# Top-k attention with two expert layers: ScalarE copies the probabilities earlier in the first steps, VectorE inverts the denominators one round later

### Which function is being tuned?

```python
scores = scale * np.matmul(q, k.transpose(0, 1, 3, 2))      # (4, 8, 576, 576), head_dim 64
kth = np.partition(scores, -32, axis=-1)[..., -32:-31]
attn = softmax(np.where(scores >= kth, scores, -1e9))
x = (attn @ v) -> (2304, 512)
h = x @ w_in                                                 # (512, 2048)
x = (np.maximum(h, 0) + np.log1p(np.exp(-np.abs(h)))) @ w_out
# then: logits = x @ w_gate; each token goes through relu(x @ w1[e]) @ w2[e]
# of its best expert e and is scaled by the gate's probability
```

### What was edited?

ScalarE's copy of the transposed probabilities (`probs_out`) moves, in steps 0 to 9, from behind the exponentials to right behind the copy of the scores, ahead of the split of w_out. VectorE's reciprocal of the denominators (`reciprocals`) moves, in blocks 11 to 71, from the round r = 1 to the round r = 2 of its top-k.

```diff
@@ -1010,13 +1010,13 @@
                         for t in cuts(i - 1):
                             cut_off(i - 1, t)
                     scores_out(i + AHEAD)
+                    if late:
+                        probs_out(i - 2)
                     if wo_unit(i) is not None:
                         split_wo(wo_unit(i))
                     if now:
                         exponentials(i - 1, 0)
                         exponentials(i - 1, 1)
-                    if late:
-                        probs_out(i - 2)
                     if wi_unit(i) is not None:
                         split_wi(wi_unit(i))
                     continue
@@ -1142,7 +1142,7 @@
                     for t in range(2):
                         if r:
                             strike(n, t, r)
-                    if r == 1 and n > MLP_AT:
+                    if r == 2 and n > MLP_AT:
                         reciprocals(n - 2)
                     for t in range(2):
                         maxima(n, t, r)
```

### What does the profiler show before the change?

How to read it: one execution, slowest core, us unless ns; L and a number is a source line. 1 busy time by engine, 2 the same in 40 slices (tenths; PEclk the granted TensorE clock), 3 DMA queues, 4 the chain that set the end, 5 groups by cost and what they waited for, 6 DMA issues and landing times.

```text
span 1063.8 us, 21596 instructions
## 1 busy us (share of the span) xinstructions
PE 1001.8 (94%) x6952; PEld 831.1 (78%) x6953; DVE 817.9 (77%) x1744; ACT 740.4 (70%) x1390; POOL 713.8 (67%) x831
## 2 busy tenths in 40 slices
PE   3567999999999999999999999999999999999996
PEld 2345788788888888888888888888887788888875
DVE  6999999999999999999999999995244622222261
ACT  2888898889999999999988999998555111111140
POOL 2789899888899899899888889889352312111101
PEclk9855899999999999999999999999999999999999
DMA  9623235343325443333444332333481421111100
GB/s 321 248 86 143 89 95 193 130 134 120 116 104 185 135 153 120 109 110 120 149 159 131 133 120 82 137 120 113 146 326 70 166 90 44 49 39 39 39 20 20
DMA packets 42110, 130.46 MB, mean 123 GB/s; under 512 B 4064, under 2 KB 17376, under 8 KB 31776
## 3 DMA queue, kind: packets, MB, share of 16 engines
q1 hardware_dynamic: 38976, 119.57, 32.3%
q0 software_dynamic: 3040, 9.70, 2.8%
HBM read 111.43 MB, written 18.09 MB: 122 GB/s over the span
## 4 chain that ended last, share of the span: by engine, by line
PE 86%; DVE 5%; ACT 3%; issue 2%; DMA 1%; POOL 1%; SPq 1%; ACTq 0%; DVEq 0%; POOLq 0%
PE psum L581 9%; PE psum L548 8%; PE psum L609 8%; PE psum L563 7%; PE psum L702 6%; PE psum L704 6%; PE psum L703 6%; PE psum L610 6%; PE psum L611 6%; PE psum L628 6%; PE psum L630 6%; PE psum L629 6%; DVE top L1117 2%; DVE work L1123 2%; PE psum L734 2%
## 5 line engine op out<-in xcount | busy, mean ns | idle before, releaser
L1117 DVE MAX8 top<-work 128x8 f32<-128x576 f32 x432 | 304.4, 747 | 0.0
L1123 DVE MATCH_REPLACE8 work<-top,work 128x576 f32<-128x576 f32 x288 | 211.9, 744 | 0.0
L609 PE MATMUL psum<-x_parts,wi_hi 128*128 128x256 f32 x576 | 171.2, 297 | 0.0
L610 PE MATMUL psum<-x_parts,wi_hi 128*128 128x256 f32 x576 | 163.1, 283 | 0.0
L611 PE MATMUL psum<-x_parts,wi_lo 128*128 128x256 f32 x576 | 163.1, 283 | 0.0
L1492 POOL TENSOR_SCALAR pr<-sc,top 128x576 f32<-128x576 f32 x64 | 142.7, 2229 | 6.4
L581 PE MATMUL psum<-prT,vtok 128*64 128x128 f32 (+3 forms) x1600 | 116.1, 285 | 13.1 <-ACT prT L881 13.1
L581 PEld LDWEIGHTS psum<-prT,vtok 128*64 128x64 f32 (+1 forms) x1600 | 84.7, 143 | 52.6 <-issue 42.3
L548 PE MATMUL psum<-kT,qT 64*128 64x64 f32 (+3 forms) x640 | 116.5, 482 | 9.5 <-ACT sc L853 8.8
L1597 POOL DMA_INDIRECT out<-ys,dst_now x19 | 19.3, 1015 | 158.1 <-DVE ys L1319 156.2
L1488 POOL TENSOR_TENSOR pr<-sc,pr 128x576 f32<-128x576 f32 x80 | 114.4, 1434 | 9.4 <-ACT pr L861 9.4
(11 more groups left out here) (206 smaller groups left out, 2250.0 us busy)
## 6 DMA issues: line engine op xcount, KB each, us to landing
wo_ring<-wo_parts SPq DMA_DIRECT2D x72, 1024.0 KB, 4.8
wo_parts<-wo_ring SPq DMA_DIRECT2D x8, 1024.0 KB, 3.8
kT<-in_k SPq DMA_DIRECT2D x16, 288.0 KB, 3.4
qT<-in_q SPq DMA_DIRECT2D x16, 288.0 KB, 4.3
vtok<-in_v SPq DMA_DIRECT2D x16, 256.0 KB, 3.0
wo_raw<-in_moe_w_out SPq DMA_DIRECT2D x1, 4096.0 KB, 14.8
wi_raw<-in_moe_w_in SPq DMA_DIRECT2D x4, 1024.0 KB, 14.2
x_rows<-x2tok SPq DMA_DIRECT2D x16, 256.0 KB, 2.5
```

The costliest lines, as they stand in the source:

```text
L609: nc.tensor.matmul(ps[:, part, :], wi_hi[:, u, kk, f], hi, start=first, stop=False)
L610: nc.tensor.matmul(ps[:, part, :], wi_hi[:, u, kk, f], lo, start=False, stop=False)
L1117: nc.vector.max(top[:, at, 8 * r:8 * r + 8], sc[:, at, :] if r == 0 else work[:, t, :]).then_inc(topk_step, 1)
L1123: nc.vector.match_replace(work[:, t, :], top[:, at, 8 * r - 8:8 * r], sc[:, at, :] if r == 1 else work[:, t, :], TAKEN).then_inc(topk_step, 1)
```

### How fast was the old version?

| | |
|---|---|
| time, median of 3 runs | 1067.22 us (1066.03 to 1067.44) |
| profiled execution: time / span | 1066.03 / 1063.8 us |
| TensorE matmul busy | 1001.8 us (94%) |
| VectorE busy | 817.9 us (77%) |
| ScalarE busy | 740.4 us (70%) |
| GpSimd busy | 713.8 us (67%) |
| chain that ended last | TensorE 86%, VectorE 5%, ScalarE 3% |

### What happened to the run time?

The edit cost 0.76% of the run time.

| | before | after |
|---|---|---|
| time, median (range), 4 runs each | 1066.64 us (1066.03 to 1067.44) | 1074.62 us (1073.86 to 1075.38) |
| ratio | | 1.0076, 95% interval 1.0063 to 1.0088 |
| span of the profiled execution | 1063.8 us | 1071.3 us |

What follows compares the result with a forecast made beforehand. TensorE bounds the long middle; VectorE's top-k limits the first ten steps. 1067.2 + 6 for the steps + 0.5 for the reciprocal = 1073.7 us; predicted 1073.5, range 1068.5 to 1078 us (8 in 10).

Steps and rivals of the forecast that it cites:

- The cost of one step: First ten steps, half clock: VectorE waits about 1.3 us; a step grows about 1.6 us, 1.2 where TensorE set 10.2.
- The steps that it counted: First ten steps: two growing by 1.6 us, two by 1.2 and one by 0.5, 6 us in all.
- That the clock decides: First ten steps at full clock: the transposes take about half as long and nearly nothing is lost.
- The reciprocal: Later reciprocal: normalising delayed a few tenths in steady state, within ScalarE's slack; perhaps 0.5 us once, as TensorE fills up.
- its waits for the denominators: Long middle: VectorE loses these waits, but gains no time because it isn't the limit there.
- The other side: First few high-clock steps and full-stage entry: earlier copy frees transit bank, winning tenths each, 1065.5 us; chance of faster 0.07.

### Why was the prediction right, and where its terms were off?

**The main cause.** ScalarE's copy of the transposed probabilities was moved ahead of the exponentials, where its data isn't there yet. ScalarE works in order, so it waits 2.66 us for TensorE's ten transposes in steps 3 to 8 (0.21 us before, when the split of w_out and the exponentials filled that time), and the exponentials come late. VectorE, which sets the pace of the first ten steps, needs their sums and waits 1.25 us a block: 11.25 us instead of 9.90. Its block 10 starts 8.2 us later (107.47 and 115.70). TensorE feels less of that, as told below, but the stage behind it, in which TensorE is busy for 149.75 of 150 us in both kernels, gives nothing back. With this move alone the kernel took 5 us more (ratios 1.0049 and 1.0046 on two chips); with the exponentials put back ahead of the copy and the split of w_out left as late as in the change, it took as long as before (ratio 1.0000, 0.9990 to 1.0010).

The Trainium skill, "PSUM — Partial Sum Buffer", section "Engine vs sequencer instructions", says that ScalarE's queue is strictly first in, first out; the trace agrees: ScalarE sat idle for 2.66 us until the copy at 101.80, and only behind it came the exponentials, whose inputs GpSimd had finished by 100.2.

**The cost of one step was right in kind, and a little high.** The prediction said that VectorE would wait about 1.3 us a block, and a step grow by about 1.6 us where VectorE had set the pace; measured were 1.25 and 11.25 - 9.90 = 1.35 us. From ScalarE's own order it made the next step start at about 79.9 less 0.3 us, a step of 11.6, and it was 11.25: its sum of the instructions was a little long. Where TensorE's own round had set the pace, a step grew by 0.9 to 1.0 us, and 1.2 was forecast.

**The steps that it counted were not those that lost most, and the end result hid it.** The prediction counted five steps, two of 1.6, two of 1.2 and one of 0.5 us, and left out steps at the higher clock. TensorE's ten transposes in steps 2 to 9, start and length in us, show what each round lost where the loss is handed on to the next stage:

| step | 2 | 3 | 4 | 5 | 6 | 7 | 8 | 9 |
|---|---|---|---|---|---|---|---|---|
| before: start | 32.39 | 43.25 | 52.78 | 62.45 | 72.80 | 83.07 | 93.38 | 103.67 |
| before: length | 2.40 | 1.91 | 1.28 | 2.37 | 2.37 | 2.37 | 2.37 | 2.36 |
| after: start | 31.89 | 43.16 | 54.41 | 65.65 | 76.90 | 88.15 | 99.40 | 109.98 |
| after: length | 2.40 | 2.37 | 2.36 | 2.37 | 2.37 | 2.37 | 2.37 | 1.55 |
| round grew by | | 0.41 | 1.72 | 1.57 | 0.90 | 0.98 | 0.94 | 0.29 |

The rounds around step 4, where the transposes had taken 1.28 us before, grew most (1.72 and 1.57 us): TensorE had needed only 9.53 and 9.67 us there, and after, with transposes of 2.36 us, it took 11.25 as in the others. The later rounds grew by 0.9 to 1.0, for in steps 5 to 9 before, TensorE's own round took 10.3 us while VectorE kept 9.9, so that part of VectorE's loss would have been waited out anyway. Together that is 6.8 us, less 0.5 us by which this execution had started earlier (the start varies by 1.1 us between the traces), less 0.8 us by which the last transposes were shorter: TensorE's first product of the dense layer slipped by 5.5 us, from 109.9 to 115.4. That is near the 6 us of the forecast, but partly by luck: steps priced too low and steps priced too high made up for each other.

Whether the change itself kept TensorE's clock down in step 4 isn't shown. The clock of single steps varies between executions: in the four traces with the early copy and no added products the transposes of steps 2 to 8 took between 1.75 and 2.40 us and never 1.28; in the three with the copy behind the exponentials, 1.28 us once, twice and not at all.

**That the clock decides was right.** The prediction said that at full clock nearly nothing would be lost. With useless transposes added to keep TensorE at the higher level of its clock, the copy in its early place cost 0.06% (interval -0.04 to 0.16%) against the kernel before, where the early copy without them cost 0.49%. The block was 10.17 us, still 0.27 us a step longer than 9.90. That it isn't seen in the time has a reason beside the order: TensorE was faster than in the kernel before too, and reached its first product of the dense layer at 108.2 us instead of 109.9. The kernel before with such transposes added wasn't measured.

**The reciprocal was mis-sized.** The prediction gave it 0.5 us at one place, where TensorE fills up, and no cost in steady state. Alone it costs nothing that the runs resolve (ratio 0.9995, 0.9986 to 1.0005). Beside the moved copy it makes ScalarE wait in step 11, 2.19 us in one trace and 1.37 in another, and not at all with only one of the two moves: VectorE reaches block 11 eight microseconds late, and the reciprocal two instructions of striking and two of maxima further on comes after ScalarE has asked for it. What that costs in time is less sure. By the ratios to the kernel before it is 2.9 us in one comparison (1.0076 against 1.0049) and 0.9 in the other (1.0054 against 1.0046), by the medians on one chip 2.0 (1074.47 against 1072.43 us, with overlapping ranges). The term was the right one at the right place, but it was worked out on the kernel before, where VectorE is early, and not on the kernel that the first move makes.

The prediction also said that VectorE would lose its waits for the denominators. It didn't: from 150 to 760 us they were 29.5 us in 28 waits before and 31.1 in 27 after. TensorE sets the pace there, so this moved no time.

**The sum.** The first product of the dense layer came 5.5 us later, its first product with w_out 7.8 us later (125.3 to 133.1) and its last one 8.0 (809.9 to 817.9), and the span grew by 7.5 us. The 2.3 us between the first two are not all the reciprocal's: with the copy moved alone the same two products came 6.0 and 7.4 us later in one trace, 5.8 and 5.5 in another. The forecast had 6.5 us in all.

**The other side.** An earlier copy could have freed the PSUM area sooner and won some tenths a step. At the lower clock it can't, as it can't start before the transposes end. At the higher clock there was something to win: in step 4 before, the transposes ended at 54.06 and the copy started at 54.87. But the changed kernel had no such step among 2 to 8, and in the kernel with the added transposes, where steps 3 to 8 were such, VectorE's block was longer all the same, 10.17 us.

### What carries over to other kernels?

In an engine's fixed order, look at what stands between a wait and the thing waited for: work that seems to delay a copy may be what hides its wait, and moving the copy up moves the wait onto all that follows. Price a second edit on the schedule that the first one makes, for slack that one used up isn't there for the other. Where an engine with a clock of two levels is partly idle, don't take the level of a single step from one profile: the same ten transposes took 1.28 us in step 4 before and 2.36 after, and a step priced at nothing lost 1.7 us.

### What did the runs show of the hardware that was not expected?

The granted clock in the trace didn't always agree with the durations. In the kernel with the exponentials ahead of the copy the column reads 1.00 in all of the first 150 us, but the transposes are as long as at 0.50. Its windows, then its TensorE timeline in the same stretch:

```profile
83.00:86.00 3.00, 2.27 (x10) 1.91 (x10) 3.00 (x8) 2.10 (x5) 2.92 (x5) 1.00 0.26 104
```

```profile
83.73 2.37 PE L563 MATMUL psum<-ident,pr 128*128 128x128 f32 x10 [1.56 <-ACT sc L853]
```

The same shows early in the kernel before: the column reads 1.00 from 28 to 38 us, and the ten transposes at 32.39 take 2.40 us. The Trainium skill, "TensorE: Matmul & The Clock Gate", section "Seeing it yourself", warns that recorded clock events can be unreliable. The trace agrees: 2.37 us at a recorded 1.00, where the kernel with the added transposes took 1.28. Where the column and the durations differ, this document goes by the durations.
